# The last block of a three-block layer: four narrowings regrouped into seven products over both batches, with weight sums made in DRAM

**Profiler page.** One profiled execution on the slowest core, in us unless ns is written; L12 is line 12 of the kernel. 1 busy time (PEld: TensorE's weight loads), 2 busy tenths in 40 slices (PEclk: granted clock), 3 DMA queues, 4 the chain that ended last, 5 costly groups with the idle time before them and its releaser, 6 DMA issues.

```text
span 712.1 us, 11835 instructions
## 1 busy us (share of the span) xinstructions
PE 704.0 (99%) x4019; PEld 606.4 (85%) x4019; DVE 495.6 (70%) x754; ACT 391.9 (55%) x808; POOL 445.6 (63%) x455
## 2 busy tenths in 40 slices
PE   8999999999999999999999999999999999999998
PEld 6787667676777767999999999999988889998886
DVE  6238787887878786677986779888865548874221
ACT  6316565665656675454454445477754447775333
POOL 5954553453353474996969969788557768853221
PEclk9999999999999999999999999999999999999999
DMA  8647755665665503121002110012212233221202
GB/s 294 188 106 209 186 121 133 164 156 143 164 157 124 110 13 82 60 78 43 15 16 89 61 60 1 31 61 87 75 48 71 75 103 120 74 76 60 72 32 90
DMA packets 41772, 68.50 MB, mean 96 GB/s; under 512 B 10224, under 2 KB 17904, under 8 KB 41712
## 3 DMA queue, kind: packets, MB, share of 16 engines
q1 hardware_dynamic: 36048, 64.81, 31.9%
q10 hardware_dynamic: 5664, 2.93, 1.4%
HBM read 44.07 MB, written 3.19 MB: 66 GB/s over the span
## 4 chain that ended last, share of the span: by engine, by line
PE 95%; DVE 2%; DMA 1%; ACT 1%; issue 1%; SPq 0%
PE ps L1381 21%; PE ps L1383 21%; PE ps L1382 21%; PE ps L1507 9%; PE ps L1493 9%; PE ps L1481 5%; PE ps L1483 4%; PE ps L1450 1%; DMA wo_raw<-in_wo 1%; DVE neg_max L1163 1%; DVE g_lo L1299 1%; PE ps L1467 0%; PE ps L1415 0%; ACT probs L803 0%; PE ps L1421 0%
## 5 line engine op out<-in xcount | busy, mean ns | idle before, releaser
L638 POOL TENSOR_TENSOR b_lo<-stage,b_hi 128x512 fp32r<-128x512 f32 x94 | 111.3, 1185 | 101.9 <-ACT b_hi L886 101.7
L1299 DVE TENSOR_TENSOR g_lo<-gate,g_hi 128x384 fp32r<-128x384 f32 x96 | 83.7, 879 | 64.9 <-ACT g_hi L975 64.8
L1163 DVE TENSOR_REDUCE neg_max<-ps 128x1 f32<-128x768 f32 x96 | 91.2, 952 | 24.2 <-PE ps L1483 24.0
L803 ACT ACTIVATE probs<-ps,neg_max 128x768 f32<-128x768 f32 x96 | 86.7, 903 | 31.5 <-DVE neg_max L1163 30.8
L975 ACT CAST g_hi<-gate 128x384 fp32r<-128x384 f32 x96 | 49.2, 514 | 90.4 <-PE ps L1383 90.4
L1493 PEld LDWEIGHTS ps<-ident,probs 128*128 128x128 f32 x576 | 65.2, 140 | 17.7 <-issue 8.3
L1493 PE MATMUL ps<-ident,probs 128*128 128x128 f32 x576 | 78.1, 277 | 0.0
L1184 DVE TENSOR_TENSOR sum_lo<-sum_raw,sum_hi 128x768 fp32r<-128x768 f32 x64 | 65.5, 1026 | 14.4 <-ACT sum_hi L862 14.1
L595 POOL TENSOR_TENSOR x_lo<-x_raw,x_hi 128x384 fp32r<-128x384 f32 x15 | 15.3, 1018 | 95.8 <-PE ps L1493 70.0
L1224 DVE COPY probs_t<-ps 128x512 f32<-128x512 f32 x96 | 64.0, 682 | 16.1 <-PE ps L1493 15.7
L1383 PE MATMUL ps<-b_hi,g_lo 128*128 128x512 f32 x192 | 74.8, 390 | 0.0
(11 more groups left out here) (129 smaller groups left out, 1846.1 us busy)
## 6 DMA issues: line engine op xcount, KB each, us to landing
stage<-in_wio SPq DMA_DIRECT2D x64, 256.0 KB, 2.6
qk_ops<-qk_split SPq DMA_DIRECT2D x32, 384.0 KB, 5.6
stage<-in_w SPq DMA_DIRECT2D x46, 256.0 KB, 3.1
qk_raw<-in_qk SPq DMA_DIRECT2D x16, 384.0 KB, 4.9
qk_ops<-qk_split SPq DMA_DIRECT2D x32, 192.0 KB, 5.2
v_raw<-in_v SPq DMA_DIRECT2D x16, 192.0 KB, 2.6
recip_all<-recip_rows SPq DMA_DIRECT2D x32, 96.0 KB, 3.0
out<-out_sb ACTq DMA_DIRECT2D x11, 256.0 KB, 2.2
```

What stands on the lines that cost most here:

```text
L638: nc.gpsimd.tensor_tensor(b_lo[n % 2][:, cols], stage[n % 2][:, cols], b_hi[n % 2][:, cols].bitcast(F32), ALU.subtract).then_inc(s_lo[half ...
L803: nc.scalar.activation(probs[g % PROBS][:].rearrange("p (a b) -> p a b", a=2), scores[g % 2], ACT.Exp, bias=neg_max[:, g:g + 1], scale=1.0 ...
L1163: nc.vector.tensor_reduce(neg_max[:, g:g + 1], scores[g % 2], AX.XY, ALU.max, negate=True).then_inc(s_max, 1)
L1299: nc.vector.tensor_tensor(g_lo[i][:], hidden(q, c, f)[0][:], g_hi[i][:].bitcast(F32), ALU.subtract).then_inc(s_glo, 1)
```

**Old kernel.**

| what | value |
|---|---|
| time, median of 3 runs | 714.46 us (713.01 to 716.13) |
| profiled execution, span | 712.1 us |
| TensorE (PE) busy | 704.0 us, 99%, 4019 matmuls |
| weight loads (PEld) | 606.4 us, 85% |
| VectorE (DVE) | 495.6 us, 70% |
| ScalarE (ACT) | 391.9 us, 55% |
| GpSimd (POOL) | 445.6 us, 63% |
| granted TensorE clock | full in all 40 slices |
| chain that ended last | PE 95%, DVE 2%, DMA 1%, ACT 1% |
| load of a half block of weights (256 KB), issue to landing, median | 3.1 us for w1 and w2, 2.6 us for block 2 |
| DMA | 68.5 MB, mean 96 GB/s |

**Task.**

```python
# attention: q, k, v (2, 8, 768, 64); 16 centroids per head
mask = argmax(q_n @ c_n) == argmax(k_n @ c_n)       # same cluster only
attn = softmax(where(mask, q @ k.T / 8, -1e9)); x = attn @ v   # -> (1536, 512)
# block 1
h = ((x @ w1) * (x @ w2)) @ w3                      # 512 -> 1024 -> 1024
x = h @ w_out                                       # 1024 -> 512
# block 2
h = x @ w_in                                        # (1536, 512) @ (512, 2048)
g = h * clip(h + 3, 0, 6) / 6
out = g @ w_out2                                    # (1536, 2048) @ (2048, 512)
```

**Change tried.** Both wide stages of block 2 now run one after the other (blocks 24 to 39), and their gated values are kept for both batches as tiles of 768 tokens. After them comes one narrowing (blocks 40 to 53): its two token halves are the two batches, its two halves of the contraction are 1024 rows each and its two column halves 256 columns each, so it is seven products of 8 steps. Each step multiplies 6 token tiles by 256 columns. The seven results are combined by VectorE and ScalarE from PSUM into four output parts. Sums of gated values are made by GpSimd (`gated_sum`). The sums of block 2's weight quarters are no longer made in SBUF: five of them, for w_in and w_out2 at once, lie in a DRAM tensor `w_sum`. SyncE copies quarters into it, and GpSimd issues DMAs that add to it. Each index of the first dimension of `w_sum` holds 2 x 8 x 128 x 256 float32, 2.1 MB.

```diff
+OUT_ORDER = (1, 2, 4, 5, 6, 7, 3)
+OUT_STEPS = 7 * STEPS
+OUT_LEAD = 5
+SECOND_COPY, THIRD_COPY = 14, 18
+w_sum = nc.dram_tensor("w_sum", (5, 2, STEPS, P, QUAD), F32, kind="Internal").ap()
...
 # SyncE, loads of weight blocks
-                    elif of < 2 * STEPS:
...
+                    if kind == "wide" and of < LATE:
                         source = w12[of % STEPS][:, halves[half]]
...
+                            source = w_sum[3:5, 0, of % STEPS] if half else wq[2:4, 0, of % STEPS]
...
+                            source = {1: wq[0], 2: wq[3], 4: w_sum[3], 5: w_sum[0], 6: w_sum[2], 7: w_sum[1], 3: wq[2]}[k][1, f:f + 2]
...
+            def copy_sums(into, source):
+                sp.dma_start(w_sum[into], source).then_inc(s_copied, 16)
...
                 spread_recips(u)
+            copy_sums(slice(0, 2), wq[1:3])
+            copy_sums(4, wq[0])
             for n in range(GATE0 + 2, BLOCKS):
+                if n == SECOND_COPY:
+                    sp.wait_ge(s_added, 16)
+                    copy_sums(2, w_sum[0])
+                if n == THIRD_COPY:
+                    sp.wait_ge(s_added, 32)
+                    copy_sums(3, w_sum[2])
+                if n == WIDE_FIRST[2]:
+                    sp.wait_ge(s_added, 48)
                 load_next(n)
...
 # GpSimd
+            def add_sums(k, into, source):
+                pool.wait_ge(s_copied, 16 * (k + 2))
+                if k:
+                    pool.wait_ge(s_added, 16 * k)
+                nc.gpsimd.dma_start(w_sum[into], source, accum_op=ALU.add, max_dma_last_dim=8192).then_inc(s_added, 16)
...
+                    if q == 0 and f == 1:
+                        add_sums(0, slice(0, 2), wq[0:2])
+                    if q == 1 and f == 4:
+                        add_sums(2, 3, wq[3])
...
+                    if q == 0 and i == 10:
+                        add_sums(1, 2, wq[2])
...
+            for i in range(OUT_STEPS):
...
+                for k, step in GATED_SUMS.get(i, ()):
+                    gated_sum(k, step)
...
 # ScalarE and VectorE, splits of a gated tile (128 x 768)
+                nc.scalar.copy(o_hi[i % OUT_LEAD][:], factor_pair(i)[:]).then_inc(s_ghi, 1)
+                nc.vector.tensor_tensor(o_lo[i % OUT_LEAD][:], factor_pair(i)[:], o_hi[i % OUT_LEAD][:].bitcast(F32),
+                                        ALU.subtract).then_inc(s_glo, 1)
...
 # TensorE
-                return three_passes(ps[:, DOWN_BANKS[q][c][i], :], g_hi[d][:, cols], g_lo[d][:, cols],
-                                    b_hi[par][:, half], b_lo[par][:, half], f == 0, f == F2T - 1)
...
+                rows, cols = slice(t * P, (t + 1) * P), slice(i % 4 * QUAD, (i % 4 + 1) * QUAD)
+                return three_passes(ps[:, bank, t % 2 * QUAD:(t % 2 + 1) * QUAD], o_hi[d][:, rows], o_lo[d][:, rows],
+                                    b_hi[par][:, cols], b_lo[par][:, cols], f == 0 and t % 2 == 0, f == STEPS - 1, True)
```

More of the change, by code:

```diff
@@ L125 @@
 MIXES = 16
+LATE = 2 * STEPS
+OUT_ORDER = (1, 2, 4, 5, 6, 7, 3)
+OUT_STEPS = 7 * STEPS
+OUT_LEAD = 5
+SECOND_COPY, THIRD_COPY = 14, 18
+OUT_BEGIN = {k: STEPS * i for i, k in enumerate(OUT_ORDER)}
+GATED_SUMS = {3 * i // 2 + 1: [(k, f)] for i, (k, f) in enumerate((k, f) for k in (6, 7, 3) for f in range(STEPS))}
 def block_of(n):
@@ L154, in quarter @@
 def quarter(g, which):
[L156 removed]
+    q, f, steps = run_of(g)
     if which == 12:
[L158 removed]
+        at = 3 * f + 4 if f < steps - 1 else 3 * steps
     elif f == 0:
@@ L166, in gated @@
 def gated(g, which):
-    q, f = divmod(g, STEPS)
+    q, f, steps = run_of(g)
     if q < 2:
         return F1T + 2 * g + {11: 1, 12: 2}[which]
-    at = {11: 4 * f if f else 1, 22: 4 * f + 2, 21: 4 * f + 3, 12: 4 * f + 5 if f < STEPS - 1 else 4 * STEPS}[which]
-    return F1T + 4 * STEPS + 4 * STEPS * (q - 2) + at
+    at = {11: 4 * f if f else 1, 22: 4 * f + 2, 21: 4 * f + 3, 12: 4 * f + 5 if f < steps - 1 else 4 * steps}[which]
+    return F1T + 2 * LATE + at
 def down_order(q):
[L177 to L180, removed]
+    return ([(c, f) for c in range(2) for f in range(2)] + [(c, f) for f in range(2, F1T - 2) for c in range(2)]
+            + [(c, f) for c in range(2) for f in range(F1T - 2, F1T)])
 def down_step(q, c, f):
-    return (2 * F1T * q if q < 2 else 4 * F1T + 2 * F2T * (q - 2)) + down_order(q).index((c, f))
+    return 2 * F1T * q + down_order(q).index((c, f))
+OUT_STEP0 = 4 * F1T
 def hidden_set(q, c, f):
@@ new lines, in program @@
+        early_at = [gate_at + pair_size * i if i < 12 else w_fold_at + pair_size * (i - 12) for i in range(F2T)]
+        x_at = [base + 4 * (i * KT * TOK + k * TOK) for i in range(2) for k in range(KT)]
+        late_at = ([mix_at] + x_at[:7] + [mix_at + pair_size] + x_at[7:] + [rest_at + pair_size * i for i in range(6)])
+        pair = [[sb(f"pair{q}{i}", [P, S], at=at[i]) for i in range(F2T)] for q, at in enumerate((early_at, late_at))]
+        less_a11 = [sb(f"less_a11{i}", [P, S], at=at + 4 * S) for i, at in enumerate(x_at)]
@@ new lines, in program @@
+        o_lo = [sb(f"o_lo{i}", [P, S], F32R, at=at[1]) for i, at in enumerate(o_at)]
+        tile_size = 4 * 2 * QUAD
+        u2 = [sb(f"u2_{i}", [P, 2 * QUAD], at=s_set[1] + tile_size * i) for i in range(3)]
+        u6 = [sb(f"u6_{i}", [P, 2 * QUAD], at=s_set[1] + tile_size * (3 + i)) for i in range(3)]
+        u4 = [sb(f"u4_{i}", [P, 2 * QUAD], at=probs_at + 4 * pair_size + tile_size * i) for i in range(3)]
+        u1 = [sb(f"u1_{i}", [P, 2 * QUAD], at=at) for i, at in
+              enumerate((s_set[0] + 2 * pair_size, part_at[2], part_at[2] + tile_size))]
@@ L314, in program @@
         assert part_at[1] + half_size <= s_set[0] and s_set[0] + 12 * BLK <= ops_at + 2 * ops_size and small_at + 6 * half_size <= w_fold_at
         assert gate_at + 24 * half_size <= small_at and part_at[3] + half_size <= ops_at + 3 * ops_size - 8 * BLK
-        out_at = [mix_at + 4 * DM * i for i in range(3)] + [w_fold_at + 8 * half_size + 4 * DM * i for i in range(2)]
-        out_sb = [sb(f"out_sb{i}", [P, DM], at=out_at[i]) for i in range(5)]
+        assert spare_at + pair_size <= w_fold_at and s_set[1] + 6 * tile_size <= s_set[0]
@@ L433, in load_next @@
                 for half in range(2):
-                    if kind == "out":
-                        source = wio[2 * of[1] + half][:, halves[1]]
-                    elif of < 2 * STEPS:
+                    sp.wait_ge(s_lo[half], n - 1)
+                    if before == "wide" and g < LATE:
+                        sp.wait_ge(s_sum, 4 * g + 4)
+                    into = stage[n % 2][:, halves[half]]
+                    if kind == "wide" and of < LATE:
                         source = w12[of % STEPS][:, halves[half]]
                     else:
[L439 to L443, removed]
+                        into = into.rearrange("p (k c) -> p k c", k=2)
+                        if kind == "wide":
+                            source = w_sum[3:5, 0, of % STEPS] if half else wq[2:4, 0, of % STEPS]
+                        else:
+                            k, f = OUT_ORDER[of // 2], of % 2 * 4 + 2 * half
+                            source = {1: wq[0], 2: wq[3], 4: w_sum[3], 5: w_sum[0], 6: w_sum[2], 7: w_sum[1], 3: wq[2]}[k][1, f:f + 2]
+                        source = source.rearrange("k p c -> p k c")
+                    sp.dma_start(into, source).then_inc(s_stage[half][n % 2], 16)
+                if kind == "wide" and of >= LATE:
+                    if of == LATE:
+                        sp.wait_ge(s_sum_lo, 2 * LATE)
+                    elif of >= LATE + 2:
+                        sp.wait_ge(s_sum_lo, sums_ready(of - 2))
+                    sp.dma_start(sum_in[of % 2][:].rearrange("p (k c) -> p k c", k=3),
+                                 w_sum[0:3, 0, of % STEPS].rearrange("k p c -> p k c")).then_inc(s_sum_in[of % 2], 16)
+            def copy_sums(into, source):
+                sp.dma_start(w_sum[into], source).then_inc(s_copied, 16)
             def load_wo(*tiles):
@@ L540, in _ @@
                 spread_recips(u)
+            copy_sums(slice(0, 2), wq[1:3])
+            copy_sums(4, wq[0])
             for n in range(GATE0 + 2, BLOCKS):
+                if n == SECOND_COPY:
[6 more added lines that the diff above has]
+                    sp.wait_ge(s_added, 48)
                 load_next(n)
[L543 to L546, removed]
+            sp.wait_ge(s_out, 16 * 12)
         def hi_half(act, half, par, n, loads):
@@ L636, in block_low_next @@
                 pool.wait_ge(s_hi[half], n + 1)
-                cols = A22 if half and block_of(n)[0] == "wide" else halves[half]
+                cols = A22 if half and WIDE_FIRST[0] <= n < WIDE_FIRST[2] else halves[half]
                 nc.gpsimd.tensor_tensor(b_lo[n % 2][:, cols], stage[n % 2][:, cols], b_hi[n % 2][:, cols].bitcast(F32),
@@ L662, in prepare @@
             def prepare(n):
-                if block_of(n)[0] == "wide":
+                if n < WIDE_FIRST[2]:
```

(177 more changed lines are left out.)

320 lines of the change are left out of this document (147 added, 173 removed).

**Effect.** The kernel now needs 7.4% more time.

The kernel after takes 767.9 us (767.3 to 768.7), against 715.2 us before in the same comparison: a ratio of 1.074, with a 95% interval of 1.072 to 1.076. The profiled execution spans 766.9 us. TensorE was busy 711.6 us, only 7.6 us more than before, so some 47 of the 55 us between the two spans are time in which it stood still.

The account below looks back on a forecast made before the run. TensorE, busy 704.0 of 712.1 us, was taken to set the end. 714.5 - 9.7 (seven products) + 11 (stall behind copies) + 3 (wait for accumulation) = 719 us, range 705 to 738.

Parts of the forecast that it names:

- The direction: Whole kernel: slower by over 0.5% at chance 0.50, within 0.5% at 0.22, faster by over 0.5% at 0.28.
- the first place of the loss: Load of block 10 on SyncE's queue, directly behind the copies of weight quarters: a TensorE stall of 11 us.
- What the seven products give: Narrowing of block 2: 1008 matmuls of 256 columns replace 576 of 512; stage from 130.6 to about 121 us, 9.7 us less.
- The first copies ahead of a block load: Copies of 6.3 MB before block 10's load hold SyncE's queue 15.8 us; less 4.8 us slack, 11 us stall.
- The wait for the accumulation: Before block 14, SyncE waits for a 4.2 MB accumulation, then copies 2.1 MB more: 3 us, between 0 and 10.
- The gated sums and the wider splits should fit beside 121 us of matmuls: Narrowing of block 2: GpSimd's gated sums and VectorE's wider splits were claimed to fit beside the matmuls, adding no time.
- Weight loads that don't hide behind 256 columns: Slow-side rival in block 2's narrowing: at 0.150 us a matmul the stage takes 151 us; no chance of its own.

**Why the prediction was wrong.**

The time was predicted as 719 us, in a range of 705 to 738, and came out as 767.9 us. The direction was named, with a chance of a half, and so was the first place of the loss; three sizes were too small, and one of them had been put at nothing without a sum. **The main cause of the slowdown is the DRAM traffic that makes the weight sums: with it left out, and block 2's loads reading plain weight quarters of the same size, the kernel took 726.5 us, 41.5 us less.** The second is GpSimd's sums of gated tiles in the narrowing: without them the kernel took 750.2 us, 17.7 us less, of which 15.1 in that stage. Without both it took 710.7 us.

- **What the seven products give** was right. The forecast put a matmul of 256 columns at 0.120 us, and 9.7 us of gain on the narrowing. The matmuls of 256 columns start 0.120 us apart. Without the traffic and without the gated sums the narrowing takes 127.5 us instead of 138.2; 12 matmuls of the wide stage, 2.1 us, merely moved out of it, so 8.6 us is the gain.
- **The first copies ahead of a block load** were named as the mechanism, and were mis-sized: a stall of 11 us forecast, 17.5 us measured in the kernel after. With the copies kept and the accumulating DMAs left out TensorE stood for 16.0 us, and the first wide stage was 18.4 us longer. Three things were missing. First the rate: the forecast let 6.3 MB hold the queue for 15.8 us, at the 398 GB/s of the fastest stretch, but the windows show 406 and 393 GB/s and then only 236 and 203, and the load behind the copies took 23.3 us to land where 3.1 us was usual, 20.2 us late. Second the slack: 4.8 us was counted, from GpSimd's first use of the block at 285.31 us. ScalarE reads it earlier, at 283.39 us in the kernel before, and its next instruction is the copy out of PSUM that TensorE waits for. A load 20.2 us late stopped TensorE for 17.5 us, so the slack was 2.7 us. Third the clock: the granted clock was at full, 2.4 GHz, while TensorE worked, fell to 0.50, 1.2 GHz, in the course of its standstill, and was still there from 306.9 to 310 us, when 10 matmuls started, 0.32 us apart instead of 0.173.
- **The wait for the accumulation** was the step that failed most: 3 us forecast, between 0 and 10. Copies and sums together cost 39.8 us in the two wide stages of block 1, and the copies alone 18.4, which leaves 21.4. The 4.2 MB accumulation took 27.0 us, and those of 2.1 MB 12.7 and 15.2 us. While the first ran, the DMA engines were 1.00 busy and moved 182 to 240 GB/s, loads included, about half of what they moved while the copies ran; two half blocks loaded beside it took 11.0 and 16.6 us to land. The forecast treated the accumulation only as something that SyncE waits for, and not as a load that slows block loads beside it. The Trainium skill, "Collectives: The Full Stack", section "The bandwidth ceiling: the fold count and why AG ≠ RS ≠ AR", says of the reducing DMA on a ring that it needs two source reads and so gives half the rate of a copy. The total rate here is about that. By landing times the ratio is smaller, 27.0 us against 16.4 us for the copy of the same 4.2 MB, each with other traffic beside it; whether the reason is the same was not tested.
- **"The gated sums and the wider splits should fit beside 121 us of matmuls"** was wrong. It was a sentence without a sum. In the 36 steps that carry the sums, matmuls need 36 x 18 x 0.120 = 78 us, while GpSimd has 18 low parts of 1.98 us and 24 sums of 2.53 us, 96 us. That is 18 us too much, and leaving the sums out gave 15.1 us in the stage. By durations of before, 1.32 us for a low part and, extended from 256 and 384 columns (0.74 and 1.02 us), about 1.9 us for a 768-wide sum, I estimate 69 us, which would have fitted. What that estimate lacks is that GpSimd and VectorE slow each other: VectorE's same 768-wide subtraction has a median of 2.046 us beside the sums and 0.959 us without them. For GpSimd it is read from durations and not from a run of its own: its low part takes 1.98 us here and 1.315 us before. The Trainium skill, "SBUF — State Buffer", in "Who interferes with whom", says that a VectorE instruction with two SBUF inputs contends with a GpSimd instruction that reads SBUF. Both sides here are of that kind, and the run agrees.
- **Not seen at all:** the two wide stages of block 2 take 119.4 instead of 112.5 us in every kernel with the change. Of the 6.9 us, 2.1 are the 12 matmuls that moved there. From 536 to 568 us TensorE waits four times for 0.8 us at a step, 3.9 us between starts beyond the usual distance. I did not test what makes it wait; GpSimd now does the sums of factors for the next stage there, and the chain that ended last runs over them and the low parts.
- **The rivals.** Weight loads that don't hide behind 256 columns, which would have given 151 us for the stage, did not happen: the loads repeat every 0.120 us too. Nor was it the place of the traffic alone. The same copies and sums issued in attention from another queue left the wide stages as before, but lengthened attention by 42 us, for 774.4 us in all.

**What to carry to other kernels.**

DMA work that is "off the engines" still has a price wherever the kernel's own loads arrive just in time: compare its duration with the slack of the loads it runs beside, not with the average DMA share. Take that slack up to the first instruction that reads the load on any engine, and look at what stands behind it in that engine's order. Don't cost an accumulating DMA at the copy rate: here 4.2 MB took 27.0 us, against 16.4 us for a copy. When work is moved between engines, add up the durations per step for each engine in the stage where it lands, and take durations from a stretch in which GpSimd and VectorE both work: here VectorE's subtraction took 2.1 times as long beside the sums, and GpSimd's low part 1.5 times as long as before. A gain of 9 us in matmuls leaves little to pay for either.

**What the runs showed of the hardware.**

- While the DRAM to DRAM copies ran, the DMA engines moved 393 to 419 GB/s and then, near the end of the first copies, 203 to 237 GB/s with a DMA share of 0.69 to 0.75, block loads included. Why the last part is slower was not tested.
- The accumulating DMAs from GpSimd took 27.0 us for 4.2 MB and 12.7 and 15.2 us for 2.1 MB. While the first ran, all DMA engines were busy, at 182 to 240 GB/s in total.
- After TensorE had stood still for 17.5 us, its granted clock was 0.50 (1.2 GHz) for the first 3 us of work and back at 1.00 within 10 us; after the 5.2 us wait it was 0.50 from 340 to 345 us, when 16 matmuls started instead of 29.
- Matmuls of 256 columns in float32r repeat every 0.120 us with new weights each time, so here neither the weight load nor a fixed cost takes over at 256 columns.
